# Combine weights turned three tiles at a time and kept once, then split and spread on chip; an eleventh place for expert weights

**Trace summary.** One profiled execution on the slowest core, in us unless ns is written; L12 is line 12 of the kernel. 1 busy time (PEld: TensorE's weight loads), 2 busy tenths in 40 slices (PEclk: granted clock), 3 DMA queues, 4 the chain that ended last, 5 costly groups with the idle time before them and its releaser, 6 DMA issues.

```text
span 414.2 us, 9764 instructions
## 1 busy us (share of the span) xinstructions
PE 378.0 (91%) x3638; PEld 278.4 (67%) x3638; DVE 275.8 (67%) x385; ACT 217.2 (52%) x362; POOL 110.7 (27%) x333
## 2 busy tenths in 40 slices
PE   6867888887988998888999999999999999999996
PEld 5644555554555336565887888888888888888885
DVE  2275497594784773207759878887888888788840
ACT  2526473482442014004767777666766676767641
POOL 0041415405240200001345332233233323332210
PEclk9998999998999999999999999999999999999999
DMA  7999999999993799930057665776666666666651
GB/s 291 399 399 408 390 415 392 414 401 404 406 373 152 273 396 409 408 145 2 24 180 253 207 221 211 254 250 205 225 220 240 212 216 220 238 215 216 216 191 51
DMA packets 48579, 111.20 MB, mean 268 GB/s; under 512 B 4128, under 2 KB 21664, under 8 KB 47392
## 3 DMA queue, kind: packets, MB, share of 16 engines
q1 hardware_dynamic: 48544, 110.71, 72.3%
HBM read 83.96 MB, written 26.74 MB: 267 GB/s over the span
## 4 chain that ended last, share of the span: by engine, by line
PE 72%; DVE 9%; issue 7%; ACT 7%; POOL 3%; DMA 1%; SPq 0%; ACTq 0%; POOLq 0%; DVEq 0%
PE ps L675 15%; PE ps L663 15%; PE ps L664 14%; PE ps L646 3%; PE ps L274 3%; PE ps L247 2%; PE ps L590 2%; PE ps L565 2%; PE ps L608 2%; PE ps L296 2%; DVE mix L1419 2%; POOL region L852 2%; ACT region L967 2%; DMA region<-k 1%; PE ps L258 1%
## 5 line engine op out<-in xcount | busy, mean ns | idle before, releaser
L663 PE MATMUL ps<-wo_hi,u_hi 128*128 128x512 f32 x288 | 112.2, 389 | 0.2 <-ACT u_hi L1122 0.2
L664 PE MATMUL ps<-wo_lo,u_hi 128*128 128x512 f32 x288 | 112.1, 389 | 0.0
L675 PE MATMUL ps<-wo_hi,u_lo 128*128 128x512 f32 x288 | 71.4, 390 | 0.9 <-DVE u_lo L1474 0.9
L675 PEld LDWEIGHTS ps<-wo_hi,u_lo 128*128 128x128 f32 x288 | 53.9, 188 | 12.5 <-DVE u_lo L1474 1.4
L663 PEld LDWEIGHTS ps<-wo_hi,u_hi 128*128 128x128 f32 x288 | 54.0, 188 | 11.8 <-ACT u_hi L1122 0.6
L664 PEld LDWEIGHTS ps<-wo_lo,u_hi 128*128 128x128 f32 x288 | 54.1, 188 | 11.2
L1445 DVE TENSOR_REDUCE st<-ps 128x1 f32<-128x1024 f32 x36 | 43.9, 1222 | 25.5 <-PE ps L646 25.5
L1135 ACT ACTIVATE wslots<-ps,st 128x1024 f32<-128x1024 f32 x36 | 40.2, 1117 | 30.8 <-DVE st L1445 30.8
L1140 ACT ACTIVATE wslots<-wslots,st 128x1024 f32<-128x1024 f32 x36 | 41.5, 1152 | 20.0 <-POOL st L928 19.9
L1455 DVE SCALAR_TENSOR_TENSOR wslots<-ps,wslots 128x1024 f32<-128x1024 f32 x36 | 44.1, 1224 | 9.2 <-ACT wslots L1135 4.8
L1474 DVE TENSOR_TENSOR u_lo<-wslots,u_hi 128x1024 fp32r<-128x1024 f32 x33 | 40.1, 1214 | 6.0 <-ACT u_hi L1128 6.0
(11 more groups left out here) (154 smaller groups left out, 537.6 us busy)
## 6 DMA issues: line engine op xcount, KB each, us to landing
u_dram<-wslots SPq DMA_DIRECT2D x33, 512.0 KB, 2.8
wslots<-u_dram SPq DMA_DIRECT2D x132, 128.0 KB, 2.7
region<-w SPq DMA_DIRECT2D x8, 2048.0 KB, 12.3
wslots<-w SPq DMA_DIRECT2D x6, 2048.0 KB, 15.7
region<-k SPq DMA_DIRECT2D x8, 1152.0 KB, 13.9
region<-q SPq DMA_DIRECT2D x8, 1152.0 KB, 20.2
out<-wslots SPq DMA_DIRECT2D x36, 256.0 KB, 2.3
region<-v SPq DMA_DIRECT2D x4, 1280.0 KB, 15.9
```

The costliest lines, as they stand in the source:

```text
L663: nc.tensor.matmul(ps[:, bank, :], u_hi[buf][:, fc, :], wo_hi[:, fc, :], start=fc == 0, stop=False)
L664: nc.tensor.matmul(ps[:, bank, :], u_hi[buf][:, fc, :], wo_lo[:, fc, :], start=False, stop=False)
L675: last = nc.tensor.matmul(ps[:, bank, :], u_lo[buf][:, fc, :], wo_hi[:, fc, :], start=False, stop=fc == FC - 1)
```

**Timings so far.**

- time, median of 3 (lowest to highest): 416.4 us (416.2 to 416.77)
- the profiled execution: its time, its span: 415.99 us, 414.2 us
- PE / DVE / ACT / POOL busy, share of the span: 91% / 67% / 52% / 27%
- DMA, mean rate over the span; 0 to 120 us: 267 GB/s; 361 to 406 GB/s
- DMA share 120 to 130, 130 to 140, 140 to 180, 180 to 200 us: 0.82, 0.32, 0.96 to 1.03, 0.01 to 0.02
- granted TensorE clock, share of full speed, 120 to 240 us: 1.00
- POOL CAST c_cat, L865, 128x576: 664 ns each, 4 times
- POOL TENSOR_TENSOR c_cat, L869, 128x576: 1410 ns each, 4 times

**Task.**

```python
p_packed = sm_attn(p, k, v)            # 8 batches, 8 heads, 576 tokens, 64 features
x = sm_attn(q, p_packed, p_packed)     # then x: 4608 x 512
logits = x @ phi                       # 4608 x 32 slots
d = softmax(logits, axis=0);  slot_input = d.T @ x       # 8 experts x 4 slots x 512
slot_out[e] = relu(slot_input[e] @ w1[e]) @ w2[e]        # w1: 8x512x1024, w2: 8x1024x512
c = softmax(logits, axis=1);  x = c @ slot_out           # c: the combine weights
h = x @ w_in;  solu = h * softmax(h)
out = ((solu - mean) / sqrt(var + 1e-6) * g_ln) @ w_out
```

**Patch.** The combine weights stay 32 columns for a token tile after scaling, and are not split in the rounds. TensorE turns three tiles at a time (96 columns to 96 partitions), three transposes for a round instead of nine, and ScalarE empties them in one copy instead of three. `cT` so has 96 partitions and 1536 columns, and `c_cat` is gone; in the room is an eleventh place, and the sixth tile of expert weights is loaded into it without a wait for the rounds. After the ninth weight tile has been used, GpSimd makes the rounded part and the remainder of the whole `cT` in two instructions, in a place that held weights, and twelve transfers copy them to the four groups of 32 partitions that the last stage's product wants. The engines' sequences differ in where the turns stand.

```diff
-        cT = sb("cT", [P, TILES * P], F32R)
+        cT = sb("cT", [3 * SLOTS, TILES // 3 * P])
+        w_place_10 = sb("w_place_10", [P, PLACE])
-        c_cat = sb("c_cat", [P, RT, P])
-                 [w_in_place[:, :]]
-        W_PLACE = [5, 0, 1, 2, 9, 3, 4, 6, 7, 8, 0, 1, 2, 9, 3, 4]
+                 [w_in_place[:, :], w_place_10[:, :]]
+        W_PLACE = [5, 0, 1, 2, 9, 10, 3, 6, 4, 7, 8, 0, 1, 2, 9, 10]
-        hT = [c_cat[:, 0:FC, :], ...
+        hT = [p_all[:, :, :, :].rearrange("p r a c -> p (r a c)").rearrange("p (c s) -> p c s", c=FC), ...
+        c_parts = [over(f"c_part{n}", [3 * SLOTS, TILES // 3 * P], F32R, region_at + 4 * (TILES * P + n * TILES // 3 * P))
+                   for n in range(2)]
+        cT_all = over("cT_all", [P, TILES * P], F32, region_at)
 # TensorE
-            def turn_c(n, r):
+            def turn_c(n):
                 pe.wait_ge(cc_ready, n + 1)
-                fill(cT_home(n, r), ("cT", n, r))
-                for t in range(3):
-                    last = nc.tensor.transpose(ps[:, BANK[cT_home(n, r)], t * P:(t + 1) * P], c_cat[:, 3 * r + t, :], ident[:, :])
+                fill(cT_home(n), ("cT", n))
+                for r in range(3):
+                    last = nc.tensor.transpose(ps[0:3 * SLOTS, BANK[cT_home(n)], r * P:(r + 1) * P],
+                                               c_sb[:, 3 * r:3 * r + 3, :].rearrange("p t s -> p (t s)"), ident[:, :])
                 last.then_inc(tc_done, 1)
 # one_round
-                if c and n < ROUNDS - 1:
-                    turn_c(n, 0)
...
                     slot_inputs(n)
                 if c and n < ROUNDS - 1:
-                    turn_c(n, 1)
+                    turn_c(n)
                 if b:
                     turn_attn(j, 1, 0)
-                if c and n < ROUNDS - 1:
-                    turn_c(n, 2)
-                if b:
                     turn_attn(j, 1, 1)
 # last_queries
                 gather_u(n)
-                turn_c(n, 0)
                 keep_on(2)
                 turn_attn(j, 0, 1)
                 turn_attn(j, 1, 0)
                 turn_u(n)
-                turn_c(n, 1)
-                turn_c(n, 2)
+                turn_c(n)
                 turn_attn(j, 1, 1)
                 slot_inputs(n)
 # expert stage
                 if 1 <= n <= 3:
                     if n == 3:
                         column_sum()
-                    turn_c(ROUNDS - 1, n - 1)
+                    if n == 1:
+                        turn_c(ROUNDS - 1)
                 first_layer(n)
 # SyncE
             load_weights(4)
+            load_weights(5)
             sp.wait_ge(s1_done, 2 * ROUNDS)
-            load_weights(5)
+            load_weights(6)
             sp.wait_ge(pk_done, 2 * ROUNDS)
-            load_weights(6)
+            load_weights(8)
             sp.wait_ge(s2t_done, 4 * ROUNDS)
             load_weights(0)
             sp.wait_ge(ts_done, 3 * ROUNDS)
             load_weights(7)
             sp.wait_ge(gu_done, ROUNDS - 1)
-            load_weights(8)
+            load_weights(9)
             sp.wait_ge(gu_done, ROUNDS)
-            load_weights(9)
+            load_weights(10)
...
-            for n in range(10, 16):
-                sp.wait_ge(w_used, n - 8)
+            for n in range(11, 16):
+                sp.wait_ge(w_used, n - 9)
                 load_weights(n)
             load_w_in(KC - 1)
+            sp.wait_ge(c_split, 2)
+            for t in range(3):
+                for g in range(4):
+                    sp.dma_start(cT_all[32 * g:32 * g + 32, t * TILES // 3 * P:(t + 1) * TILES // 3 * P],
+                                 c_parts[g % 2][32 * t:32 * t + 32, :].bitcast(F32)).then_inc(cT_in, 16)
 # GpSimd: high_c and low_c are gone from the rounds
+            pool.wait_ge(w_used, 9)
+            pool.wait_ge(emptied[cT_home(ROUNDS - 1)], number["cT", ROUNDS - 1])
+            nc.gpsimd.tensor_copy(c_parts[0][:, :], cT[:, :]).then_inc(c_split, 1)
+            pool.wait_ge(c_split, 1)
+            nc.gpsimd.tensor_tensor(c_parts[1][:, :], cT[:, :], c_parts[0][:, :].bitcast(F32), ALU.subtract).then_inc(c_split, 1)
             def c_copy(m, x):
-                nc.gpsimd.tensor_copy(c_cur[x % 2][:, :], cT[:, bass.ds(tile(m, x) * P, P)].bitcast(F32))\
+                block = (x % 3) * (TILES // 3) + x // 3
+                nc.gpsimd.tensor_copy(c_cur[x % 2][:, :], cT_all[:, bass.ds(2 * P * m + block * P, P)])\
                   .then_inc(c_cur_ready, 1)
+            pool.wait_ge(cT_in, 16 * 12)
             pool.wait_ge(g_psum, 2)
 # ScalarE
-            def evacuate_c(n, r):
-                act.wait_ge(tc_done, 3 * n + r + 1)
-                nc.scalar.activation(cT[:, (RT * n + 3 * r) * P:(RT * n + 3 * r + 3) * P], ps[:, BANK[cT_home(n, r)], 0:3 * P],
-                                     ACT.Copy).then_inc(emptied[cT_home(n, r)], 1)
+            def evacuate_c(n):
+                act.wait_ge(tc_done, n + 1)
+                nc.scalar.activation(cT[:, RT // 3 * n * P:RT // 3 * (n + 1) * P], ps[0:3 * SLOTS, BANK[cT_home(n)], 0:3 * P],
+                                     ACT.Copy).then_inc(emptied[cT_home(n)], 1)
 # last_queries
                 rescale(n)
-                evacuate_c(n, 0)
                 exp_b(j, 2)
                 evacuate_attn(j, 0, 1)
-                evacuate_c(n, 1)
-                evacuate_c(n, 2)
                 evacuate_attn(j, 1, 0)
+                evacuate_c(n)
                 evacuate_attn(j, 1, 1)
 # VectorE, before c_sb is written
+                wait(dve, tc_done, n)
```

More of the change, by code:

```diff
@@ L105, in build @@
         places = [wslots[:, n, :] for n in range(3)] + [region[:, PLACE * n:PLACE * (n + 1)] for n in range(6)] + \
-                 [w_in_place[:, :]]
-        W_PLACE = [5, 0, 1, 2, 9, 3, 4, 6, 7, 8, 0, 1, 2, 9, 3, 4]
+                 [w_in_place[:, :], w_place_10[:, :]]
+        W_PLACE = [5, 0, 1, 2, 9, 10, 3, 6, 4, 7, 8, 0, 1, 2, 9, 10]
         w_in_sb = places[5].rearrange("p (k f) -> p k f", k=KC)
         wo_raw = wslots[:, 3, :].rearrange("p (c d) -> p c d", c=FC)
-        hT = [c_cat[:, 0:FC, :], mix[:, 0:1024].rearrange("p (c s) -> p c s", c=FC)]
+        hT = [p_all[:, :, :, :].rearrange("p r a c -> p (r a c)").rearrange("p (c s) -> p c s", c=FC), mix[:, 0:1024].rearrange("p (c s) -> p c s", c=FC)]
         h_sb = mix[:, 1280:2304]
@@ L142, in build, with cT_home @@
         s2 = ps[:, 6:8, :].rearrange("p a b -> p (a b)")[:, 0:6 * P]
-        def cT_home(n, r):
-            return (("T1", "T1", "Q1") if n < ROUNDS - 1 else ("T0", "T1", "T0"))[r]
+        def cT_home(n):
+            return "Q1" if n < ROUNDS - 1 else "T0"
         def home(kind):
@@ L160, in build @@
         p_in = [sem("p_in0"), sem("p_in1")]
-        phi_in, g_in, w_out_in, y_out0, y_out1 = (sem(n) for n in (
-            "phi_in", "g_in", "w_out_in", "y_out0", "y_out1"))
+        phi_in, g_in, w_out_in, cT_in, y_out0, y_out1 = (sem(n) for n in (
+            "phi_in", "g_in", "w_out_in", "cT_in", "y_out0", "y_out1"))
         w_slot_in = [sem(f"w_slot_in{n}") for n in range(len(places))]
@@ L179, in build @@
                 "m_ready", "c_sum", "slot_norm", "dve_step"))
-        attn_ready, cc_ready, pool_step = sem("attn_ready"), sem("cc_ready"), sem("pool_step")
+        attn_ready, cc_ready, c_split = sem("attn_ready"), sem("cc_ready"), sem("c_split")
         w_used, h_ready, hT_psum, soT_psum, g_psum, den_psum, slotT_psum, colsum = (sem(n) for n in (
@@ L856, in scale_c @@
                 nc.gpsimd.tensor_tensor(c_sb, c_sb, rsum[:, :].unsqueeze(2).to_broadcast([P, RT, SLOTS]), ALU.mult)\
[L857 to L869, removed]
+                  .then_inc(cc_ready, 1)
             def scale_w_out(fc, n):
@@ L887, in one_round @@
                     scale_c(n)
-                    high_c(n)
-                    low_c(n)
                 if b:
@@ L1099, in _ @@
                     one_round(j)
-            for r in range(3):
-                evacuate_c(ROUNDS - 1, r)
+            evacuate_c(ROUNDS - 1)
             for gg in range(2):
```

**After the run.** New time over old: 1.0097, so slower.

The changed kernel takes 422.01 us, the median of four runs (418.7 to 425.14), beside 416.48 us before (416.2 to 416.77). The ratio, 1.0097 with a 95% interval of 1.0063 to 1.013, leaves out the run of 425.14 us, which counts as a slow one. So the kernel is about 1% slower, clear of the noise. The longer executions show a lower mean granted TensorE clock: 418.7 us at 0.987, 425.14 us at 0.972. In the more numerous runs further down both kernels spread by about 5 us. The profiled execution is the shortest of the four, 418.7 us, with a span of 416.9 us against 414.2.

What follows compares the result with a forecast made beforehand. Bound by the order of small TensorE, ScalarE and VectorE steps ending the attention rounds, then the expert stage's TensorE-VectorE chain; gains of 1.3, about 0.3 and 0.4 us sum to 2.0, 416.4 to 414.4 us, between 413.0 and 416.3.

Steps and rivals of the forecast that it cites:

- It should be hidden: GpSimd's split, about 1.8 + 3.8 us, and the transfers begin near 160 us; result first asked for at 188.7 us, so no cost.
- the strongest way to the other side: GpSimd's split slows the output weights' high and low parts (3.5 and 4.4 us) by half: 4 us back, 418.4 us; slower 0.11.
- Twelve small transfers: Added with the split behind the expert products, beginning near 160 us; expected to be hidden, with no time of their own.
- the turn behind the column sum: In the expert stage this TensorE turn goes, 0.4 us gained; the other two fill a wait for the VectorE sum.
- the six transposes that go before the last queries: Of nine TensorE transposes of combine weights on the chain, three remain at about 0.5 us, so 1.3 us go.
- the eleventh place: Brings the last weight loads some 5 us forward; buys nothing by itself, as every tile had arrived before its product.

**Why the prediction was wrong.**

The forecast was 414.4 us, and faster. The kernel became slower, 422.01 against 416.48 us, and 419.53 against 416.91 us when both were run again.

**The main cause is what the change adds behind the expert products.** On one chip the kernel before took 416.91 us, the changed kernel 419.53 us, and the changed kernel without the split on GpSimd and without the twelve transfers 412.7 us. So the rest of the change gains 4.2 us, and split and transfers cost 6.8. With the split alone the time was 417.55 us (4.85 more), with the transfers alone 422.26 us (9.6 more).

**"It should be hidden" was the step that failed.** The forecast priced the split at 5.6 us (it took 1.46 + 3.48) and saw that its result is not asked for until 188.7 us in the kernel before. Both hold, but an instruction that nobody waits for can still hold up its neighbours.

- The split's second instruction, GpSimd's subtract, ran from 160.67 to 164.15 us. VectorE's subtract for the low part of the output weights, which also reads two operands from SBUF, started at 161.91 us and took 6.52 us instead of 4.42. 164.15 + 4.42 is 168.57 us, and it ended at 168.43: to within 0.14 us it stood still until GpSimd was done. With the split moved behind it, and without the copies, the subtract took 4.42 us and the kernel 413.69 us, against 416.35 before on that chip. The Trainium skill ("SBUF — State Buffer", Who interferes with whom) says that a VectorE instruction with two SBUF inputs and a GpSimd instruction that reads SBUF lock one another out, and whoever starts first holds the ports for its whole length. The traces agree: VectorE's subtract lost 2.1 us, and GpSimd's, which had started first, took 3.48 us beside it and 3.48 us alone.
- The forecast did name this as the strongest way to the other side, at 4 us on two instructions, with a time of 418.4 us. That this is near the profiled 418.7 us is luck: ScalarE's high part was not touched, 3.61 us with and without, and in that trace the copies' stops of 0.39 and 1.91 us cost as much as the low part. What it missed is that the 2.1 us are not the whole price: TensorE then waits 3.3 us instead of 1.3, and in some executions its granted clock falls to 0.50 of full speed, 1.2 GHz, behind that wait; the next product took 3.64 us instead of 1.92.

**"Twelve small transfers" was the other.** They are 192 KB each, 2.3 MB in all, and were never priced. They ran behind the last expert weights at 204 to 223 GB/s with the DMA engines at 0.86 to 1.01, where the weights ran at 406 to 417 GB/s; the last was issued at 171.6 us and landed at about 186 us. In that time TensorE stopped in the middle of expert products, always 33 or 13 matmuls into one: 0.39 and 1.91 us in the first profiled execution, 2.94 us in another, 4.74 us with the transfers alone. With six copies instead of twelve the stop was gone, and the time was 414.36 us, on a chip where the kernel before took 416.35.

The stops are waits for the next piece of TensorE's own program, which comes in packets of 16 KB over the same DMA engines. The profile names no releaser, but the times of the packets on its queue `instruction` show it: the piece for the last expert product landed at 178.0 us without copies, at 181.3 us with six, and at 185.07 us with twelve and no split, and there TensorE went on 1.56 us later, at 186.63 us. All 52 stops without a named releaser, over 0.3 us, in the eight traces ended 1.2 to 1.7 us after such a packet had landed.

**Why the transfers alone cost more than with the split.** In both traces the piece of program began to arrive when the copies ran out, at 183.8 and 183.6 us. With the split, TensorE came to the place 2.4 us later (184.30 against 181.89 us) and so waited less; the two prices do not add up (4.85 and 9.6, together 6.8). Alone, the copies made it stand still for 4.74 us, and the clock fell to 0.50: the 51 matmuls behind the stop took 3.20 us against 1.72, and the next product with `w_in` 3.44 against 1.92.

**The gain was mis-sized too, on the low side.** The forecast had 2.0 us; without split and transfers it is 4.2 us. In the one profiled execution of that kernel 1.9 us of it are seen in the span: about 0.5 us up to VectorE's long sum at 139 us (0.95 us in the changed kernel's first trace; the forecast had 1.6), 0.35 us for the turn behind the column sum (forecast 0.4), and 1.1 us about the last expert product, which before stood behind a stop of 0.52 us at 181 us, in the product with `w_in`, and started late.

- The forecast took 1.3 us for the six transposes that go before the last queries, and counted as work 0.29 us in which TensorE stood still among them. It waited for its program there: before 0.29 us, until 102.35 us; in the changed kernel 2.03 us, until 102.34 us. In both the packet had landed at 100.9 us. What the change took away ahead of the packet became a longer wait for it, and VectorE's next step on the chain began 0.6 us earlier (106.33 against 106.94 us).
- The stop of 0.52 us was such a wait as well, with the packet at 179.05 to 180.08 us. There the eleventh place, which the forecast gave nothing, may have a part: the loads were through by about 175 instead of 180 us (DMA share 0.06 from 175 to 180 us against 0.93), and the packet was there in time. It was not tried alone. The other 2 us of the median are open; the profiled execution, 414.1 us, was the longest of its four.

**What to carry to other kernels.**

An instruction that is off the chain is hidden only if it shares nothing with the chain: look at what runs beside it on VectorE or GpSimd with two SBUF operands, and place it in a stretch where the other is idle. Work out the bytes of on-chip copies and give them the rate of the partitions that they touch; then ask what else comes over the same DMA engines in that time, the program included. A wait that grows can cost more than its length: the split that stretched one from 1.3 to 3.3 us cost 4.85 us by the medians, against 1.5 us placed where it stretched none, and the granted clock can fall behind such a wait. And a stop of TensorE that names no releaser is worth holding against the packets of the `instruction` queue: here most of what was taken off the chain ahead of such a stop only made it longer.

**What the runs showed of the hardware.**

- A GpSimd subtract of 96 x 1536 elements held up a VectorE subtract of two SBUF operands by 2.1 us of the 2.24 us that they overlapped, in three executions (6.52, 6.52 and 6.51 us instead of 4.42), and was not slowed itself (3.48 us, alone 3.48).
- Copies between groups of 32 partitions on chip kept the DMA engines busy (1.01 from 175 to 180 us with the transfers alone) at 223 GB/s, about half of the 406 to 417 GB/s of the weight loads. The Trainium skill ("SBUF — State Buffer", Door 1: The DMA port swizzle) says that 32 partitions reach 8 of 16 ports, with about 218 GB/s as the limit; the traces come near it, with 204 to 223 GB/s.
- TensorE stopped for up to 4.74 us inside a run of matmuls whose operands were all there, and went on 1.56 us after a 16 KB packet of the queue `instruction` had landed. Counted from the start of the expert product two before the one that it stopped, that packet began after 8.8 us with twelve copies on the DMA engines, 3.9 us with six and 1.6 us with none. Shorter stops of this kind are in every trace, the longest in the kernel before 2.31 us, in the rounds.
- Within or behind waits of 3.3 to 4.7 us TensorE's granted clock went to 0.50 in three of the four profiled executions that had one, and stayed at 1.00 in the one first profiled.
